# Later slots for the blocks of the maximum, a moved cast, and low parts of the last pair on VectorE

### Which function is being tuned?

```python
def _attn_ref(q, k, v):
    q_pool = q.reshape(B, H, S // 2, 2, D).mean(axis=3)
    scores = scale * np.matmul(q_pool, k.transpose(0, 1, 3, 2))
    scores = scores - np.max(scores, axis=-1, keepdims=True)
    attn = np.exp(scores)
    attn = attn / (np.sum(attn, axis=-1, keepdims=True) + 1e-09)
    return np.matmul(attn, v).astype(np.float32)
# q, k, v: (4, 8, 1152, 64) f32; the output as x (2304 x 512) goes through
#   silu(x @ w_in) @ w_out                     w_in 512 x 2048
#   ((x @ w1) * (x @ w2)) @ w3 @ w_out         w1, w2 512 x 1024, w3 1024 x 1024
```

### What was edited?

The blocks of steps 4 to 9 go two slots later in their unit (up to slot 10, the unit's end), those of steps 13 to 15 two slots later too; in the first pair the block of step 2 is at slot 4 and no longer at 0. The cast of the value piece 1 on VectorE goes from after the low part of unit 2 to after the reduction that opens unit 3. All low parts of the last pair are VectorE's, and read the exact exponential from SBUF; GpSimd does its other work of that pair sooner. The third key block is loaded, cast and subtracted ahead of the second half of the queries. The even row of the maximum is placed in one copy in place of two. The warm-up has 16 slots in place of 22.

```diff
-    BLOCK_AT = {17: 10, 0: 10, 2: 0, **{s: s + 1 for s in range(3, 10)}, 11: 0, **{s: s - 8 for s in range(12, 16)}}
+    BLOCK_AT = {17: 10, 0: 10, 2: 0, 3: 4, **{s: min(s + 3, 10) for s in range(4, 10)}, 11: 0, 12: 4,
+                **{s: s - 6 for s in range(13, 16)}}
...
-            mrow = [sb(f"mrow{j}", [Q], F32R, st) for j in range(2)]
+            mrow = [sb(f"mrow{j}", [QPAD], F32R, st) for j in range(2)]
...
-        LO_POOL = len(POOL_UNITS) * PAIRS - 1
+        LO_POOL = len(POOL_UNITS) * (PAIRS - 1)
+        LAST = UNITS * (PAIRS - 1)
...
-            return n % UNITS in POOL_UNITS and n != ALL - 2
+            return n < LAST and n % UNITS in POOL_UNITS
...
+        IN_SBUF = [n for n in range(ALL) if by_pool(n) or n >= LAST]
+        SLOT = {n: i % 2 for i, n in enumerate(IN_SBUF)}
+        SLOT_BEFORE = {n: IN_SBUF[i - 2] for i, n in enumerate(IN_SBUF) if i >= 2}
...
             first_k(1)
+            first_k(2)
             first_q(1)
-            first_k(2)
...
             k_lo(0, 1)
+            k_lo(0, 2)
             pool.wait_ge(q_first[1], 16)
...
-            k_lo(0, 2)
...
-            normalize(PAIRS - 1, 1, lo_done(ALL - 3))
+            p = PAIRS - 1
+            v_lo(p, 1)
+            v_lo(p, 2)
+            w_lo(p)
+            normalize(p - 1, 1, (winL_ready, PAIRS))
+            normalize(p - 1, 0, (normalized, 2 * p - 1))
+            normalize(PAIRS - 1, 1, (normalized, 2 * p))
...
-                if by_pool(n):
-                    need(act, pL_pool, pool_order(n) - 1)
-                    act.activation(pF[pool_order(n) % 2][:], scores, ACT.Exp, scale=SCALE).then_inc(pF_ready, 1)
+                if n in SLOT:
+                    if n in SLOT_BEFORE:
+                        act.wait_ge(*lo_done(SLOT_BEFORE[n]))
+                    act.activation(pF[SLOT[n]][:], scores, ACT.Exp, scale=SCALE).then_inc(pF_ready, 1)
...
-                last = Q // P * P
-                act.copy(mrow[p % 2][:, 0:last].rearrange("p (t e d) -> p t e d", e=2, d=D)[:, :, 0, :],
-                         pairbank[0][:, 0, 0:last // 2].rearrange("p (t d) -> p t d", d=D)).then_inc(m_placed_even, 1)
-                act.copy(mrow[p % 2][:, last:Q], pairbank[0][:, 0, last // 2:last // 2 + D]).then_inc(m_placed_even, 1)
+                act.copy(mrow[p % 2][:].rearrange("p (t e d) -> p t e d", e=2, d=D)[:, :, 0, :],
+                         pairbank[0][:, 0, 0:QT * D].rearrange("p (t d) -> p t d", d=D)).then_inc(m_placed_even, 1)
...
             k_hi(0, 1)
+            k_hi(0, 2)
             q_hi(0, 1)
-            k_hi(0, 2)
...
-                dve.tensor_tensor(pL[r][:], stbank[n % 2], pH[r][:].bitcast(F32), ALU.subtract).then_inc(pL_dve, 1)
+                exact = pF[SLOT[n]][:] if n in SLOT else stbank[n % 2]
+                dve.tensor_tensor(pL[r][:], exact, pH[r][:].bitcast(F32), ALU.subtract).then_inc(pL_dve, 1)
...
+                    if u == LAG + 1 and not first:
+                        v_hi(p, 1)
                     if n > 0 and not by_pool(n - 1):
                         p_lo(n - 1)
...
-                    if u == 2 and not first:
-                        v_hi(p, 1)
...
-                    pe.wait_ge(*((pF_ready, n - 1) if by_pool(n - 2) else lo_done(n - 2)))
+                    pe.wait_ge(*((pF_ready, n - 1) if n - 2 in SLOT else lo_done(n - 2)))
...
-            keep_busy(22)
+            keep_busy(16)
...
                     at = BLOCK_AT.get(u, 10)
+                    if p == 0 and u == LAG:
+                        at = 4
```

More of the change, by code:

```diff
@@ L270, in width @@
             return slice(0, min(TILE, TOK - t * TILE))
-        LO_POOL = len(POOL_UNITS) * PAIRS - 1
+        LO_POOL = len(POOL_UNITS) * (PAIRS - 1)
+        LAST = UNITS * (PAIRS - 1)
         LO_DVE = ALL - LO_POOL
         def by_pool(n):
-            return n % UNITS in POOL_UNITS and n != ALL - 2
+            return n < LAST and n % UNITS in POOL_UNITS
         def pool_order(n):
-            return n // UNITS * len(POOL_UNITS) + sum(1 for u in POOL_UNITS if u < n % UNITS) - (n == ALL - 1)
+            if n >= LAST:
+                return LO_POOL
+            return n // UNITS * len(POOL_UNITS) + sum(1 for u in POOL_UNITS if u < n % UNITS)
+        IN_SBUF = [n for n in range(ALL) if by_pool(n) or n >= LAST]
+        SLOT = {n: i % 2 for i, n in enumerate(IN_SBUF)}
+        SLOT_BEFORE = {n: IN_SBUF[i - 2] for i, n in enumerate(IN_SBUF) if i >= 2}
         def lo_done(n):
@@ L463, in p_lo @@
                 r = n % RING
-                pool.tensor_tensor(pL[r][:], pF[pool_order(n) % 2][:], pH[r][:].bitcast(F32), ALU.subtract
+                pool.tensor_tensor(pL[r][:], pF[SLOT[n]][:], pH[r][:].bitcast(F32), ALU.subtract
                                    ).then_inc(pL_pool, 1)
@@ L502, in _ @@
             k_lo(1, 1)
-            for p in range(PAIRS):
-                first, more, more2 = p == 0, p + 1 < PAIRS, p + 2 < PAIRS
+            for p in range(PAIRS - 1):
+                first, more2 = p == 0, p + 2 < PAIRS
                 n = UNITS * p
-                if more:
-                    k_lo(p + 1, 2)
+                k_lo(p + 1, 2)
                 p_lo(n + 1)
@@ L511, in _ @@
                     v_lo(p, 1)
-                if more:
-                    q_lo(p + 1, 1)
+                q_lo(p + 1, 1)
                 p_lo(n + 4)
@@ L529, in _ @@
                 p_lo(n + 15)
[L530 to L533, removed]
+                p_lo(n + 16)
+                v_lo(p + 1, 0)
                 if more2:
                     k_lo(p + 2, 1)
-            normalize(PAIRS - 1, 1, lo_done(ALL - 3))
+            p = PAIRS - 1
[5 more added lines that the diff above has]
+            normalize(PAIRS - 1, 1, (normalized, 2 * p))
             normalize(PAIRS - 1, 0, (normalized, 2 * PAIRS - 1))
@@ L987, in score_t @@
                 if u == 0:
-                    pe.wait_ge(m_placed_even, 2 * (p + 1))
+                    pe.wait_ge(m_placed_even, p + 1)
                     pe.wait_ge(m_placed_odd, p + 1)
                 if n >= 2:
-                    pe.wait_ge(*((pF_ready, n - 1) if by_pool(n - 2) else lo_done(n - 2)))
+                    pe.wait_ge(*((pF_ready, n - 1) if n - 2 in SLOT else lo_done(n - 2)))
                 keys, q = slice(c * P, (c + 1) * P), qhalf(a)
@@ L1067, in _ @@
                     if u == UNITS - 1 and item is not None:
-                        pe.wait_ge(m_placed_even, 2 * (p + 2))
+                        pe.wait_ge(m_placed_even, p + 2)
                         pe.wait_ge(m_placed_odd, p + 2)
```

### What does the profiler show before the change?

How to read it: one execution, slowest core, us unless ns; L and a number is a source line. 1 busy time by engine, 2 the same in 40 slices (tenths; PEclk the granted TensorE clock), 3 DMA queues, 4 the chain that set the end, 5 groups by cost and what they waited for, 6 DMA issues and landing times.

```text
span 1291.0 us, 26235 instructions
## 1 busy us (share of the span) xinstructions
PE 1279.6 (99%) x10980; PEld 1152.0 (89%) x10980; DVE 604.9 (47%) x904; ACT 588.9 (46%) x1081; POOL 364.6 (28%) x312
## 2 busy tenths in 40 slices
PE   8999999999999999999999999999999999999999
PEld 6999999999999999888888888888988888888888
DVE  6788788888887878443212111111156222222222
ACT  3777777777777776743322222222245212121111
POOL 4566766666666666510000000000000000000000
PEclk9999999999999999999999999999999999999999
DMA  4222222222222211021000000001052000000001
GB/s 141 66 69 64 71 75 74 75 74 75 75 74 74 75 56 38 20 67 49 17 1 1 1 1 1 1 1 49 2 180 98 1 1 34 1 33 1 33 5 46
DMA packets 26007, 58.60 MB, mean 45 GB/s; under 512 B 7200, under 2 KB 8736, under 8 KB 25888
## 3 DMA queue, kind: packets, MB, share of 16 engines
q1 hardware_dynamic: 25888, 56.91, 13.9%
HBM read 52.04 MB, written 4.79 MB: 44 GB/s over the span
## 4 chain that ended last, share of the span: by engine, by line
PE 97%; DVE 1%; POOL 0%; DMA 0%; issue 0%; ACT 0%; SPq 0%; POOLq 0%; DVEq 0%; ACTq 0%
PE psum L945 19%; PE psum L946 19%; PE psum L947 19%; PE psum L1021 18%; PE psum L962 10%; PE psum L998 9%; PE psum L1000 3%; DVE mx L734 1%; PE psum L973 1%; DMA kraw<-in_kT 0%; POOL pL L464 0%; POOL kL L450 0%; ACT pH L554 0%; PE psum L1031 0%; POOL qsum L492 0%
## 5 line engine op out<-in xcount | busy, mean ns | idle before, releaser
L734 DVE TENSOR_REDUCE mx<-psum 128x2 f32<-128x768 f32 x240 | 228.5, 957 | 72.0 <-PE psum L962 69.8
L554 ACT ACTIVATE pH<-psum 128x576 fp32r<-128x576 f32 x288 | 187.9, 653 | 145.6 <-PE psum L1000 142.7
L464 POOL TENSOR_TENSOR pL<-pF,pH 128x576 fp32r<-128x576 f32 x111 | 158.3, 1426 | 148.2 <-ACT pF L561 148.1
L876 DVE TENSOR_TENSOR gL<-gF,gH 128x512 fp32r<-128x512 f32 (+1 forms) x80 | 52.2, 653 | 310.3 <-ACT gH L636 310.3
L1021 PE MATMUL psum<-pH,vH 64*128 64x288 f32 x1152 | 187.9, 297 | 1.9 <-POOL pL L464 0.9
L1021 PE MATMUL psum<-pH,vL 64*128 64x288 f32 x1152 | 185.6, 292 | 0.0
L1021 PE MATMUL psum<-pL,vH 64*128 64x288 f32 x1152 | 185.4, 292 | 0.0
L633 ACT ACTIVATE gF<-psum 128x512 f32<-128x512 f32 (+1 forms) x80 | 44.4, 556 | 269.8 <-PE psum L947 269.8
L768 DVE TENSOR_TENSOR pL<-psum,pH 128x576 fp32r<-128x576 f32 x177 | 132.8, 750 | 35.1 <-ACT psum L563 35.1
L1021 PEld LDWEIGHTS psum<-pH,vH 64*128 64x128 f32 x1152 | 123.5, 185 | 4.4 <-POOL pL L464 1.6
L1021 PEld LDWEIGHTS psum<-pH,vL 64*128 64x128 f32 x1152 | 123.9, 185 | 0.0
(11 more groups left out here) (104 smaller groups left out, 2799.0 us busy)
## 6 DMA issues: line engine op xcount, KB each, us to landing
vraw<-in_v SPq DMA_DIRECT2D x16, 576.0 KB, 4.6
qraw<-in_qT SPq DMA_DIRECT2D x15, 576.0 KB, 5.0
kraw<-in_kT SPq DMA_DIRECT2D x15, 576.0 KB, 3.8
rsums<-recips SPq DMA_DIRECT2D x32, 144.0 KB, 3.1
wstage<-in_w_in SPq DMA_DIRECT2D x16, 256.0 KB, 4.6
fstage<-in_w3T SPq DMA_DIRECT2D x8, 512.0 KB, 4.7
w12stage<-in_w SPq DMA_DIRECT2D x8, 512.0 KB, 4.7
outT<-oS SPq DMA_DIRECT2D x4, 1024.0 KB, 4.2
```

The costliest lines, as they stand in the source:

```text
L464: pool.tensor_tensor(pL[r][:], pF[pool_order(n) % 2][:], pH[r][:].bitcast(F32), ALU.subtract).then_inc(pL_pool, 1)
L554: act.activation(pH[r][:], scores, ACT.Exp, scale=SCALE).then_inc(pH_ready, 1)
L734: dve.tensor_reduce(mx[:, qt, :, kb], bank[:, :, 0:KW], AX.X, ALU.max).then_inc(max_taken, 1)
L876: dve.tensor_tensor(gL[r][:, w], gF[:, w], gH[r][:, w].bitcast(F32), ALU.subtract).then_inc(gL_ready, 1)
```

### What were the times without the change?

| what | before |
|---|---|
| time, median of 3 runs | 1292.6 us (1292.46 to 1293.97) |
| the profiled execution, its own time | 1292.74 us |
| its span in the profile | 1291.0 us |
| PE busy | 1279.6 us (99%) |
| DVE busy | 604.9 us (47%) |
| ACT busy | 588.9 us (46%) |
| POOL busy | 364.6 us (28%) |
| granted TensorE clock | 1.00 |
| chain that ended last, share of PE | 97% |

### What was predicted before the run?

TensorE was taken to set the time, with 97% of the chain of waits its own. Gains of 4.5 (steady pairs), 0.9 (start), 0.6 (first pair) and 1.8 us (last pair) sum to 7.8 us: 1284.8, predicted 1285 us, range 1280 to 1290.

### Did it help?

About level: a run takes 0.23% less time than it did.

| | before | after |
|---|---|---|
| median | 1292.72 us (1292.46 to 1293.97, 12 runs) | 1290.07 us (1289.34 to 1290.69, 12 runs) |
| ratio to before | | 0.9977, 95% interval 0.9968 to 0.9986 |
| span of the profile | 1291.0 us | 1287.8 us |

The kernel is 2.65 us faster, 0.2%. The twelve times after lie in two groups of six, 1289.34 to 1289.78 us and 1290.36 to 1290.69 us; the median lies between them, where no run fell. The kernel before has two groups too, eight times of 1292.46 to 1292.94 us and four of 1293.86 to 1293.97 us. The medians of the lower groups are 2.9 us apart, those of the upper ones 3.4 us.

The account below looks back on a forecast made before the run.

Parts of the forecast that it names:

- The waits taken away: Steady pairs, block weight loads waiting for PSUM banks: 0.5 us a pair, nearly all to go with moved cast and later blocks.
- The cost: End of each pair, step 15's block two slots later: new wait of 0.2 us at the load transposing the negated maximum.
- no slack: Transposing load at 521.15, right after VectorE's unbroken work from reduction (519.22) to negated maximum (521.10): cannot absorb a later block.
- net gain: Steady part: waits removed less the new wait, 0.3 us a pair, 4.5 us for 15 pairs.
- strongest way to the other side: Late blocks delay VectorE's low parts, freeing score banks later: 0.5 us a pair uncounted, about 1296 us without edge gains; slower 0.05.
- The moved cast: VectorE's 0.54 us value cast goes behind the reduction; with later blocks, nearly all of 0.5 us a pair should go.
- The last pair: TensorE's several waits for GpSimd's low parts, 0.30 us in one row, ended by VectorE's 0.75 us subtraction: about 1.8 us.
- The start and the first pair: Start: VectorE's 0.53 us loss for the third key block and shorter warm-up, about 0.9 us; first pair's later block, perhaps 0.6 us.

### Why was the prediction wrong?

Some words first. A pair of heads has 18 units. In each, TensorE goes through slots of two matmuls: four of scores, six of values of earlier units, and in most units one block of the row maximum (three slots, 0.53 us), numbered by its step. The values need a low part, a subtraction by VectorE or GpSimd.

Predicted were 1285 us (1280 to 1290), a gain of 7.8 us; measured were 1290.07 us, a gain of 2.65 us. The direction held. Of the 5.2 us missed, 3.1 lie in the steady pairs and 1.7 in the last pair; the rest, 0.4 us, fits a start that is fast in some executions only.

**The main cause: the wait moved.** A TensorE block that is put behind other slots of its unit no longer gives those slots its 0.53 us of cover. With the block of step 15 two slots later, the values of unit 13 came ahead of it and met a low part that GpSimd had not finished, since it does two multiplications of 1.43 us first: a new wait of 0.27 us a pair. Later blocks in steps 7 to 9, all at the unit's last slot, added 0.17 us a pair. Against this stood 0.53 us taken away in units 3, 4 and 13. The middle pair went from 33.26 to 33.18 us. With nothing moved on TensorE and one of GpSimd's multiplications put behind that low part, the wait vanished, the pair took 32.97 us and the kernel 1287.67 us, 2.4 us less than the changed one.

**The waits taken away: right.** The prediction read 0.5 us a pair of block waits from the trace and said that nearly all would go. 0.53 us went.

**The cost: the step that failed.** The prediction charged the later blocks with one new wait of 0.2 us a pair, where TensorE transposes the negated maximum at the end of the pair, and so came to a net gain of 0.3 us. It saw "no slack" only there. At that transposing load the wait rose from 0.04 to 0.09 us, because the wait in unit 15 had already held TensorE up (with that one gone it was 0.14 us); the whole unit 17 became 0.05 us shorter. The cost came from two other places, 0.27 us at GpSimd's low part and 0.17 us in units 7 to 9. The first could be read from the trace of before: the values of unit 13 had 0.5 us to spare and the block ahead of them was worth 0.53 us, besides the 0.25 us that unit 13 lost before and no longer does. The net gain was 0.08 us a middle pair, and with the last pair but one 1.4 us, where the prediction had 4.5 us for 15 pairs. Its strongest way to the other side, late blocks that delay VectorE's low parts and so the scores, is in the trace, but small: the scores of unit 8 start 0.06 us late, which is part of the 0.17 us.

**The bank sets a pace.** All blocks of a pair share one pair of PSUM banks. From the load of one block to the load of the next take at least 1.93 to 1.97 us: matmuls, the reduction of 0.96 us and the hand-overs. A unit without waits is 1.85 us long. In steps 3 to 9 the kernel before put each block one slot (0.13 us) later than the one ahead and thus kept the pace; its waits were where something else came between. The change put the last three at one slot (step 8 moved by one slot, step 9 not at all). With the slots of before put back and the rest of the change kept, the waits in units 7 to 9 and 15 were gone and those of units 4 and 13 back (0.24 and 0.25 us), the pair took 33.22 us and the kernel 1291.12 us: the new slots as such are worth 0.04 us a middle pair. With one multiplication behind the low part and steps 5 to 9 at slots 7, 7, 8, 9, 10, the delay of 0.18 us moved to units 5 and 6 and the pair stayed at 32.97 us. With only step 15 back at its slot 7, right after a block at slot 8, the values did not wait, but the block did: 33.05 us.

**The moved cast: off.** It did take the wait away from step 3, and gave it to step 4. Alone it and the single copy of the maximum are worth 0.04 us a pair.

**The last pair: mis-sized.** It was to give 1.8 us by ending the waits for GpSimd's low parts, and gave 0.15 us. Those waits went (0.60, 0.60 and 0.65 us in units 3, 12 and 15); waits for VectorE's took their place (0.21, 0.32, 0.79 and 0.60 us in units 7, 10, 12 and 13). VectorE's subtraction was reckoned at the 0.75 us that it takes from PSUM. With both inputs in SBUF, two took 1.65 and 1.98 us while GpSimd multiplied, itself at 1.73 us in place of 1.43 in the second multiplication, and three others 1.21 to 1.61 us beside GpSimd's subtractions. Read from PSUM, all took 0.75 us beside the same multiplications, but they then held the score banks longer, and the kernel took 1291.02 us, its last pair 31.47 us against 30.60 us before the change. What the pair would take from SBUF with GpSimd idle was not run. The Trainium skill, page "SBUF — State Buffer", section "Who interferes with whom", states that a VectorE instruction with two SBUF inputs contends with a GpSimd instruction that reads SBUF, and one with at most one such input (outside the 2-port perf modes) does not. The traces agree on both counts: 1.98 us against 0.75 us beside the same multiplications.

**The start and the first pair: right in size, where the start is fast.** Predicted were 0.9 and 0.6 us; the profile has 1.01 and 0.60 us. But in three of six profiles with the shorter warm-up TensorE ran its first blocks at the lower clock up to 10.2 to 10.7 us, the first scores came at 23.24 to 23.32 us against 23.36 before, and of the start almost nothing was left. The profile of the kernel with one multiplication later has such a slow start too (23.26 us), so its 2.4 us are, if anything, too little: 0.21 us in each of 13 pairs make 2.7 us. The third key block, the warm-up and the first pair's block were not taken apart.

Still open: why units 0, 2, 11 and 12 keep 0.09 to 0.19 us each in every kernel was not tried; that the two groups of times after come from the start is likely and not shown, as the kernel before has two groups with the longer warm-up.

### What carries over to other kernels?

To move a piece of work later on the busiest engine is also to move all that it passes earlier: for each consumer that is passed, read from the trace how long its operand had been ready, and take the cover and the stalls removed upstream out of that margin. Where one buffer is shared by a chain of producer and consumer, work out its full cycle (fill, hand-over, drain, hand-over) and space its uses by at least that; no choice of slots gets below it. A cost taken from one operand placement does not hold for the other when a neighbouring engine works at the same time.

### What did the hardware show beyond that?

- Subtractions of 128 x 576 on VectorE: 0.75 to 0.76 us from PSUM and SBUF at all times (165 in the changed kernel, 177 before); from two SBUF operands 0.69 to 0.76 us in 13 of 18 and 1.21 to 1.98 us in the five that started while GpSimd was at a multiplication or subtraction on SBUF. One that started 0.16 us ahead of such a subtraction took 0.75 us, and GpSimd's took 1.46 us in place of 1.01 us.
- TensorE's first blocks after the warm-up start either 0.18 or 0.32 us apart, the latter up to 10.2 to 10.7 us. An estimate at one column a cycle makes 384 columns 0.32 us at 1.2 GHz and 0.16 us at 2.4 GHz. In all eight traces the spacing is the long one up to where the record of the granted clock begins, at full speed, and the short one behind it (3.96 to 6.63 us in five, 10.23 to 10.65 us in three); ahead of that the rows read 1.00, although the spacing says that the matmuls ran at the lower clock. With 22 warm-up slots the matmuls of the warm-up itself, 288 columns, start 0.240 us apart up to 4.41 us and 0.13 us apart from 4.58 us on.
- The idle time between warm-up and first block does not tell the two starts apart: 0.79, 0.90 and 1.37 us with the fast spacing, 0.86 to 0.92 us with the slow one. The Trainium skill, page "TensorE: Matmul & The Clock Gate", Part 1, says that the number of slow matmuls at a kernel's start varies from run to run of the same kernel. The profiles here agree: of six with the same start, three still ran slow 4 us into the blocks.
